# One product over 128 rows for the two sums of a linear-attention output

**Trace summary.** One profiled execution on the slowest core, in us unless ns is written; L12 is line 12 of the kernel. 1 busy time (PEld: TensorE's weight loads), 2 busy tenths in 40 slices (PEclk: granted clock), 3 DMA queues, 4 the chain that ended last, 5 costly groups with the idle time before them and its releaser, 6 DMA issues.

```text
span 936.2 us, 16704 instructions
## 1 busy us (share of the span) xinstructions
PE 923.7 (99%) x6998; PEld 768.4 (82%) x6998; DVE 506.1 (54%) x992; ACT 347.3 (37%) x623; POOL 143.7 (15%) x151
## 2 busy tenths in 40 slices
PE   8999999999999999999999999999999999999996
PEld 7998888888888888888888888888888888888885
DVE  7887768868776777687222254333343343343331
ACT  5755333324333333432233343333333332332332
POOL 1157111111211111111014431010010010010000
PEclk9999999999999999999999999999999999999999
DMA  9932321112220311200033320110200201100101
GB/s 335 335 112 72 105 93 59 59 59 93 76 99 23 128 59 59 92 2 2 1 119 100 102 84 1 37 32 1 67 1 1 68 1 34 35 1 1 34 1 36
DMA packets 34721, 61.29 MB, mean 65 GB/s; under 512 B 2640, under 2 KB 20816, under 8 KB 34640
## 3 DMA queue, kind: packets, MB, share of 16 engines
q1 hardware_dynamic: 34208, 59.88, 19.3%
q10 hardware_dynamic: 432, 0.30, 0.1%
HBM read 50.72 MB, written 9.44 MB: 64 GB/s over the span
## 4 chain that ended last, share of the span: by engine, by line
PE 94%; issue 2%; DVE 2%; DMA 1%; POOL 0%; ACT 0%; SPq 0%; DVEq 0%; POOLq 0%
PE bank L468 31%; PE bank L507 21%; PE bank L583 21%; PE bank L488 16%; PE bank L412 1%; PE bank L383 1%; PE bank L437 1%; PE bank L417 1%; PE bank L444 1%; DVE wts L852 1%; DMA fqk<-in_qkf 1%; DVE fqk L762 0%; DVE att L799 0%; DVE fqk L747 0%; PE bank L397 0%
## 5 line engine op out<-in xcount | busy, mean ns | idle before, releaser
L468 PE MATMUL bank<-xp,wts 128*128 128x512 f32 (+1 forms) x1368 | 310.1, 378 | 1.1 <-DVE xp L840 0.8
L468 PEld LDWEIGHTS bank<-xp,wts 128*128 128x128 f32 x1368 | 241.6, 188 | 47.0 <-DVE xp L840 1.0
L583 PE MATMUL bank<-xp,wts 128*128 128x512 f32 x864 | 211.4, 389 | 0.0
L507 PE MATMUL bank<-hp,wts 128*128 128x512 f32 x864 | 211.1, 389 | 0.0
L507 PEld LDWEIGHTS bank<-hp,wts 128*128 128x128 f32 x864 | 162.2, 188 | 33.7
L583 PEld LDWEIGHTS bank<-xp,wts 128*128 128x128 f32 x864 | 162.2, 188 | 33.7
L653 ACT CAST hp<-hp_raw 128x512 fp32r<-128x512 f32 (+1 forms) x172 | 104.2, 606 | 201.0 <-DVE hp_raw L918 113.1
L939 DVE TENSOR_TENSOR hp_raw<-act_out 128x512 f32<-128x512 f32 x96 | 80.8, 842 | 178.7 <-ACT act_out L729 178.7
L858 DVE TENSOR_TENSOR hp<-hp_raw,hp 128x512 fp32r<-128x512 f32 (+1 forms) x172 | 119.3, 693 | 89.5 <-ACT hp L653 89.2
L488 PE MATMUL bank<-hp,wts 128*128 128x512 f32 (+1 forms) x684 | 160.0, 378 | 0.0
L488 PEld LDWEIGHTS bank<-hp,wts 128*128 128x128 f32 x684 | 120.8, 188 | 22.8
(11 more groups left out here) (66 smaller groups left out, 558.3 us busy)
## 6 DMA issues: line engine op xcount, KB each, us to landing
fqk<-in_qkf SPq DMA_DIRECT2D x24, 512.0 KB, 5.2
vn<-in_vt SPq DMA_DIRECT2D x24, 288.0 KB, 5.4
wts_raw<-in_w SPq DMA_DIRECT2D x12, 576.0 KB, 11.4
fqk<-in_qkf SPq DMA_DIRECT2D x24, 260.0 KB, 4.0
fqk<-in_qkf SPq DMA_DIRECT2D x24, 256.0 KB, 3.2
wts_raw<-in_w SPq DMA_DIRECT2D x16, 384.0 KB, 3.5
x2d<-x2s SPq DMA_DIRECT2D x6, 768.0 KB, 5.3
xp_raw<-x2d SPq DMA_DIRECT2D x6, 768.0 KB, 4.2
```

What stands on the lines that cost most here:

```text
L468: mm = nc.tensor.matmul(banks[bank][:, 0:tokens.size], wts[:, slot, wpart, bass.ts(t, P)], xp[c % 2][:, xpart, t, tokens], start=(i == 0), ...
L507: mm = nc.tensor.matmul(banks[ACC2[t]][:], wts[:, 2 * j + 1, wpart, bass.ts(t, P)], hp[(N1 + m) % HS][:, hpart, :], start=(j == 0 and i == 0),
L583: mm = nc.tensor.matmul(banks[UP2[m % 4]][:], wts[:, 2 * j, wpart, bass.ts(t, P)], xp[g % 2][:, xpart, t, :], start=(i == 0), stop=(i == 3 ...
```

**Old kernel.**

| | before |
|---|---|
| median of 3 runs | 938.38 us (937.67 to 938.41) |
| profiled execution, its own time | 937.83 us |
| span of its profile | 936.2 us |
| TensorE, products busy | 923.7 us (99%), 6998 instructions |
| VectorE busy | 506.1 us (54%) |
| ScalarE busy | 347.3 us (37%) |
| GpSimd busy | 143.7 us (15%) |
| DMA | 61.29 MB; 335 GB/s in the first two of 40 slices, 65 GB/s on average |
| granted TensorE clock | 0.998 |

**Task.**

```python
f = 1.0 / (1.0 + np.exp(-f_logit))
state = np.zeros((B, H, D, D), dtype=np.float32)
for t in range(S):
    state = f[:, :, t, :, None] * state + np.einsum('bhd,bhe->bhde', k[:, :, t], v[:, :, t])
    y[:, :, t] = np.einsum('bhd,bhde->bhe', q[:, :, t], state)
x = y.transpose(0, 2, 1, 3).reshape(B * S, H * D)
rms = np.sqrt(np.mean(x * x, axis=-1, keepdims=True) + 1e-06)
xn = x / rms * rms_g
x = (silu(xn @ w_gate) * (xn @ w_val)) @ w_out      # 384 -> 1536 -> 384
r = np.maximum(x @ w_in2, 0.0)                      # 384 -> 2048
out = (r * r) @ w_out2
```

**Patch.** Masked scores and q come to lie in one operand: `qatt` for the second head of a pair, and the loaded `fqk` for the first, so that one half of the partitions holds q and the other half masked scores. The other operand, `stv`, holds the state in one half and v in the other. A single product over 128 partitions then sums both. ScalarE copies half of q into `qatt` and the two states into `stv`; v is loaded a second time into `stv`, in the layout that `below` gives it on the host. Outputs of both heads lie in one bank. `second_state` moves between the two masks, and for the first units a state of zeros is set.

```diff
-        vn = [sb(f"vn{i}", [P, H + PAIRS, D]) for i in range(IN)]
+        vn = [sb(f"vn{i}", [P, H, D]) for i in range(IN)]
+        stv = [sb(f"stv{i}", [P, 2, PARTS, PAIRS, D]) for i in range(2)]
-        att = [sb(f"att{i}", [P, PAIRS, PARTS, C]) for i in range(2)]
+        qatt = sb("qatt", [P, PAIRS, PARTS, C])
...
+        def heads_q(u, r):
+            return (cols(u, QUERY).rearrange("p (a c t) -> p a c t", a=PAIRS, c=PARTS), qatt[:])[r]
...
-                sp.dma_start(vn[u % IN][:], vt[b, c]).then_inc(v_loaded[u % IN], 16)
+                sp.dma_start(vn[u % IN][:], vt[b, c, :, 0:H, :]).then_inc(v_loaded[u % IN], 16)
+            def load_below(u):
+                c, b = divmod(u, B)
+                if u >= 2:
+                    sp.wait_ge(y_made, u - 1)
+                for r in range(2):
+                    sp.dma_start(stv[u % 2][half(1 - r), r, :, :, :].rearrange("p c a n -> p (c a) n"),
+                                 vt[b, c, half(1 - r), H:2 * H, :]).then_inc(stv_loaded[u % 2], 16)
...
             load_v(0)
+            load_below(0)
             load_w1(0)
             load_f(2)
             load_v(1)
+            load_below(1)
...
             for u in range(IN, UNITS):
+                load_below(u - 1)
                 load_f(u)
...
             def outputs(u):
-                qg, v = cols(u, QUERY), vn[u % IN]
+                pe.wait_ge(stv_loaded[u % 2], 32 * (u // 2 + 1))
                 pe.wait_ge(scores_masked, 4 * u + 4)
-                pe.wait_ge(second_made, u + 1)
-                if u >= B:
-                    pe.wait_ge(first_decayed, u - B + 1)
+                pe.wait_ge(q_copied, u + 1)
+                pe.wait_ge(second_copied, 2 * u + 2)
+                if u < B:
+                    pe.wait_ge(zeros_set, 4)
+                else:
+                    pe.wait_ge(first_copied, 2 * (u - B) + 2)
                 for p in range(PAIRS):
                     for r in range(2):
                         for c in range(PARTS):
-                            if u >= B or c > 0:
-                                st = (first_st, second_st)[c]
-                                nc.tensor.matmul(banks[bank_set(u)[r]][half(c), bass.ts(p, D)],
-                                                 qg[half(r), part_cols(p, c)], st[half(r), p, :], start=(p == 0),
-                                                 stop=False, skip_group_check=True)
-                    for r in range(2):
-                        for c in range(PARTS):
-                            mm = nc.tensor.matmul(banks[bank_set(u)[r]][half(c), bass.ts(p, D)],
-                                                  att[u % 2][half(r), p, c, :],
-                                                  v[half(r), 2 * p + r if r == c else H + p, :],
-                                                  start=(p == 0 and u < B and c == 0), stop=(p == PAIRS - 1),
-                                                  skip_group_check=True)
+                            mm = nc.tensor.matmul(
+                                banks[bank_set(u)[1]][half(c), bass.ds((r * PAIRS + p) * D, D)],
+                                heads_q(u, r)[:, p, c, :], stv[u % 2][:, r, c, p, :], start=True, stop=True)
                 mm.then_inc(y_made, 1)
...
+            def copy_q(u):
+                act.wait_ge(q_gated, u + 1)
+                if u > 0:
+                    act.wait_ge(y_made, u)
+                nc.scalar.copy(heads_q(u, 1)[half(1)], heads_q(u, 0)[half(1)]).then_inc(q_copied, 1)
+            def copy_first(u):
+                act.wait_ge(first_decayed, u - B + 1)
+                for r in range(2):
+                    nc.scalar.copy(stv[u % 2][half(r), r, 0, :, :], first_st[half(r)]).then_inc(first_copied, 1)
+            def copy_second(u):
+                act.wait_ge(second_made, u + 1)
+                for r in range(2):
+                    nc.scalar.copy(stv[u % 2][half(r), r, 1, :, :], second_st[half(r)]).then_inc(second_copied, 1)
...
                     if at == 0:
                         if u + 1 < UNITS:
                             gate_rev(u + 1)
+                    if at == 0 and u > 1:
+                        copy_second(u)
...
+                    if at == 5 and u + 1 < UNITS:
+                        copy_q(u + 1)
+                        if u + 1 >= B:
+                            copy_first(u + 1)
...
             def mask(u, r):
                 if r == 1:
                     dve.wait_ge(scores_made, u + 1)
+                    if u > 0:
+                        dve.wait_ge(y_made, u)
                 else:
                     dve.wait_ge(kv_made, u + 1)
+                    dve.wait_ge(q_copied, u + 1)
                 for c in range(PARTS):
                     nc.vector.tensor_tensor(
-                        att[u % 2][half(r), :, c, :],
+                        heads_q(u, r)[half(1 - r), :, c, :],
...
                     if at == 0:
                         mask(u, 1)
+                        second_state(u)
                         mask(u, 0)
-                        second_state(u)
...
+            for i in range(2):
+                for r in range(2):
+                    nc.vector.memset(stv[i][half(r), r, 0, :, :], 0.0).then_inc(zeros_set, 1)
```

More of the change, by code:

```diff
@@ L148, in fused @@
         qk_loaded = [sem(f"qk_loaded{i}") for i in range(IN)]
-        v_loaded = [sem(f"v_loaded{i}") for i in range(IN)]
+        v_loaded, stv_loaded = [sem(f"v_loaded{i}") for i in range(IN)], [sem(f"stv_loaded{i}") for i in range(2)]
         ident_loaded, causal_loaded, gains_loaded = sem("ident_loaded"), sem("causal_loaded"), sem("gains_loaded")
@@ L155, in fused @@
         rev_made, inverse_made, fwd_made = sem("rev_made"), sem("inverse_made"), sem("fwd_made")
-        k_gated, q_gated = sem("k_gated"), sem("q_gated")
+        k_gated, q_gated, q_copied = sem("k_gated"), sem("q_gated"), sem("q_copied")
+        zeros_set, first_copied, second_copied = sem("zeros_set"), sem("first_copied"), sem("second_copied")
         scores_made, scores_masked = sem("scores_made"), sem("scores_masked")
@@ L213, in outputs_of @@
         def outputs_of(u):
-            first = bank_set(u)[0]
-            return bank[:, first:first + 2, 0:PAIRS * D]
+            return banks[bank_set(u)[1]][:, 0:DM]
+        def heads_q(u, r):
+            return (cols(u, QUERY).rearrange("p (a c t) -> p a c t", a=PAIRS, c=PARTS), qatt[:])[r]
         def by_tile(x):
             return x.rearrange("p (k t) -> p k t", k=KT)
-        def by_bank(x):
-            return x.rearrange("p (r m) -> p r m", r=2)
         places = {2: (10, 15, 19), 3: (21, 24, 28), 4: (31, 34, 38), 5: (42, 45, 49), 6: (52, 54, 57), 7: (58, 60, 63)}
@@ L349, in _ @@
                     send_x2(u // B - 2)
+            load_below(UNITS - 1)
             send_x2(GROUPS - 2)
@@ L619, in squares @@
                     act.wait_ge(x_turned, u)
-                nc.scalar.activation(by_bank(normed(u)), outputs_of(u), ACT.Square, scale=float(DM) ** -0.5,
+                nc.scalar.activation(normed(u), outputs_of(u), ACT.Square, scale=float(DM) ** -0.5,
                                      accum_out=ms[:, 0:1]).then_inc(ms_made, 1)
@@ L696, in _ @@
             gate_fwd(1)
+            copy_q(0)
+            copy_second(0)
             squares(0)
             copy_kgn(1)
+            copy_q(1)
             gate_rev(2)
             copy_x(0)
+            copy_second(1)
             for n in range(N1):
@@ L814, in second_state @@
                     dve.wait_ge(kv_added, u)
+                if u > 0:
+                    dve.wait_ge(second_copied, 2 * u)
                 if u < B:
@@ L834, in normalize @@
                     dve.wait_ge(gains_loaded, 16)
-                nc.vector.scalar_tensor_tensor(by_bank(normed(u)), outputs_of(u), ms[:, 2:3], by_bank(gains[:]),
+                nc.vector.scalar_tensor_tensor(normed(u), outputs_of(u), ms[:, 2:3], gains[:],
                                                ALU.mult, ALU.mult).then_inc(xs_made, 1)
@@ L899, in _ @@
             mask(0, 1)
+            second_state(0)
             mask(0, 0)
-            second_state(0)
             inverse(1)
@@ L908, in _ @@
             mask(1, 1)
+            second_state(1)
             mask(1, 0)
-            second_state(1)
             least_decay(0)
@@ L964, in decay_state @@
                 if u > B:
-                    pool.wait_ge(y_made, u)
+                    pool.wait_ge(first_copied, 2 * (u - B))
                 nc.gpsimd.tensor_tensor(first_st[:], state[:, u % B, :, :], decays[0], ALU.mult).then_inc(first_decayed, 1)
@@ L1481, in values @@
         v = v.reshape(B, PAIRS, 2, CHUNKS, PARTS, C, D)[..., ::-1, :].transpose(0, 3, 4, 5, 1, 2, 6)
-        moved = np.stack([v[:, :, 1, :, :, 0], v[:, :, 0, :, :, 1]], axis=2)
-        return np.concatenate([v.reshape(B, CHUNKS, P, H, D), moved.reshape(B, CHUNKS, P, PAIRS, D)], axis=3)
+        below = v[..., ::-1, :].transpose(0, 1, 5, 3, 2, 4, 6)
```

(1 more changed line is left out.)

**Forecast.** The prediction took TensorE to bound the kernel, busy for 923.7 of 936.2 us. It summed 938.4 + 0 for the halved passes + 0.5 for the crowded start to about 938.8 us, range 932 to 948.

**Effect.** Change in run time: +0.59%.

The changed kernel takes 943.5 us (942.96 to 944.25, 4 runs) against 938.39 us before: the ratio is 1.0059, 95% interval 1.0046 to 1.0071. It is slower by 5.1 us. The profiled execution took 942.96 us, its span is 940.9 us.

What follows compares the result with a forecast made beforehand.

Steps and rivals of the forecast that it cites:

- half the passes would bring nothing: Outputs of each unit: each column half still has 16 passes, again 1.07 us; no gain, 24 x 0 us.
- 67 ns a pass: Outputs before the change: the 64 by 64 quarters writing part 1 have 16 passes each, 67 ns each, side by side.
- The 0.1 us a unit: Outputs on TensorE: a cheaper change of the array's shape could give back 0.1 us a unit, 2.4 us.
- The rival: Outputs: two products sharing all 128 rows go one after another, 2.14 us a unit, 964 us; about one chance in ten.
- the allowance of 0.5 us for the crowded start: First 40 us: 0.5 us for the zeros and each unit's 96 KB more of loads, about 0.3 us.
- the copies of the second state alone: ScalarE: 384 elements a partition take 0.48 us, which bounds each copy of a state; two take under 0.96 us.
- a unit at 270 us: Middle unit: second state ready at 270.78, outputs begin 1.36 us later at 272.14; copies mostly stay off this path.
- no change likeliest: Whole kernel: chances given as faster 0.26, same 0.45, slower 0.29.

**Why the prediction was half right.**

The cause of the 5.1 us: ScalarE's new copies of q and of the states cost 3.6 to 4.0 us in the first 80 us of the kernel, and the second load of v about 1 us before the first feed-forward step. Four kernels with and without each show it, as ratios to the kernel before (those without leave out the data that the copies or the load would bring, and the waits for it; those without the load move 96 KB a unit less than the kernel before):

| | with the second load | without |
|---|---|---|
| with the copies | 1.0059 | 1.0049 |
| without | 1.0021 | 1.0006 |

The copies are 1.0059 - 1.0021 and 1.0049 - 1.0006, times 938 us (by these ratios the whole loss is 5.5 us); the load is 0.9 to 1.4 us by the same reckoning. Its intervals overlap, but the first silu of the feed-forward steps shows it too: it starts at 20.11 us in the kernel with the change, at 19.02 us without that load and at 19.00 us before.

- **That half the passes would bring nothing was right.** The forecast took the two column halves to run side by side, so that a chain of 16 passes sets the time whether 64, 48 or 32 are issued. The outputs of a unit hold TensorE for 1.07 us after and 1.08 us before, and with neither copies nor the load the kernel takes 938.31 us, ratio 1.0006 (0.9997 to 1.0016). Its 67 ns a pass was 1.07 us / 16, and that holds a tail: in the trace after, passes on one half start 58 ns apart, and from the last start to the next product another 0.15 us go by. The 0.1 us a unit that a cheaper change of the array's shape could have given back came to 0.01 us. The Trainium skill, TensorEngine Tiling (Array Packing), section Key Properties, says that different tiles can load weights and multiply in parallel; the trace agrees for halves that share all rows, 32 passes in 1.07 us.
- **The rival, products over 128 rows that run one after another and a time of 964 us, didn't come:** the 32 passes of a unit would then have taken 2.14 us, and they took 1.07 us.
- **The step that failed is the allowance of 0.5 us for the crowded start.** The loss measured 5.1 us, 3.6 to 4.0 us of it the copies, which the forecast had put at nothing. It priced the copies of the second state alone (each under 0.48 us; measured 0.35 us) and left out q's, 0.62 us a unit, and those of the first state. And it asked only whether the outputs would wait for the copies. It read a unit at 270 us, where the state is ready 1.36 us ahead of the outputs, and carried that over to all units. At that unit it holds, and in the change as it was made the outputs wait nowhere. But in ScalarE's timeline the gates of the next unit, silu and the copy of x stand behind the copies, and for silu and that copy TensorE waits. Behind the scores of the third unit ScalarE waits 0.72 us for the state and copies 0.72 us; silu then keeps TensorE waiting for 1.77 us. TensorE's idle time from 20 to 80 us grew from 1.2 to 5.1 us.
- **That ScalarE was busy for only 37% of the span said nothing about the start.** From 20 to 80 us it went from 38.7 to 42.6 us of 60. The feed-forward steps are at their narrowest there (128 and 256 tokens), so the time between two silus that TensorE gives ScalarE is short: 1.6 us between the fifth and the sixth in the kernel before, 8.6 us between the 20th and the 21st. That this is why the loss is confined to the start is argued and not tested. From 100 us on the same copies cost nothing: the silus stay 5.8 us later than in the kernel before, and the last is 5.55 us later.
- **The forecast called no change likeliest, 938.8 us;** it is 943.5 us. It lies inside the range of 932 to 948 because that range was wide, and not because the forecast saw this cost: so far that is luck.

What stays open is how the copies' cost splits between the copying and ScalarE's waits for the state. Cut to one element the copies still cost about half, but the intervals of the times (1.0027 to 1.0056 against 1.0046 to 1.0071) overlap, so the half rests on how late the silus are in one execution each. At the silu behind the third unit's scores both count: with the copies moved so that ScalarE no longer waits, TensorE still waits 1.58 us for it, against 0.36 us without copies. Moving them elsewhere in ScalarE's queue made 943.02 us at best, with new waits of the outputs, so it isn't shown whether some other place would save the loss. Copies on another engine weren't tried.

**What to carry to other kernels.**

Count passes per part of the array, not in all: where parts run side by side, a merge of two products into one over twice the rows leaves each part's chain as long as it was. What a merged operand needs to be put together is paid on another engine, and its price is the delay of whatever stands behind it in that engine's queue. Look for that in the densest stretch of the kernel, here the first 80 us, not at a unit in the middle or at the mean busy share.

**What the runs showed of the hardware.**

A ScalarE copy of one element a partition took 0.19 us, of 192 elements 0.35 us and of 512 elements 0.62 us, each on 64 partitions. Products of 128 rows by 64 columns, on the two column halves in turn, started 29 ns apart on average (six groups of four from 277.91 to 278.61 us), or 33 ns with the tail of the 1.07 us, while one load of weights took 138 ns by its record. So loads and products of several passes overlap. The Trainium skill, TensorE: Matmul & The Clock Gate, section The mechanism, says in its list of what overlaps that a weight load does so with running products only when its row group differs; above that list it also allows a load into the background weight buffer. Here all of them have the same rows, and the kernel after shows (weight loads of one shape, xcount | busy us, mean ns | idle before; then from the timeline products and the next group's weight loads; ends of products are modelled):

```profile
L429 PEld LDWEIGHTS bank<-stv,qatt 128*64 128x64 f32 x384 | 19.6, 138 | 0.0
...
277.76 0.32 PE L429 MATMUL bank<-stv,fqk 128*64 128x48 f32 x4
277.87 0.20 PEld L429 LDWEIGHTS bank<-stv,qatt 128*64 128x64 f32 x4
```

The loads from 277.87 us fall into the products from 277.76 to 278.08 us, so the trace doesn't bear out the rule of the list taken by itself, and the trace decides. Which buffer a load goes to it doesn't show.
